# Three PSUM banks instead of two for the hidden activations of the second expert layer, with the search results sharing one bank

### What is the reference?

```python
def _moe2_ref(x, w_gate, w1, w2) -> np.ndarray:
    N, D = x.shape
    E = w_gate.shape[1]
    cap = N // E
    logits = x @ w_gate
    flat = logits.flatten()
    order = np.argsort(-flat)
    assigned = -np.ones(N, dtype=np.int64)
    counts = np.zeros(E, dtype=np.int64)
    for idx in order:
        tok, e = (int(idx) // E, int(idx) % E)
        if assigned[tok] >= 0 or counts[e] >= cap:
            continue
        assigned[tok] = e
        counts[e] += 1
        ...
    out = np.zeros((N, D), dtype=np.float32)
    for e in range(E):
        mask = assigned == e
        h = np.maximum(x[mask] @ w1[e], 0.0)
        out[mask] = h @ w2[e]
```

### Which lines change?

Hidden block number `n` over all experts goes to bank 0, 1 or 6 in turn (before: bank 0 or 1). TensorE may therefore start block `n` once the low part of block `n - 3` is written (before: `n - 2`). Bank 6 held the spread search counts (`any_full`) and the found counts (`count_found`); both move to bank 7, beside the counts of `count` in columns 0 to 15: columns 64 to 79 and 128 to 143. The order of instructions on every engine is the same.

```diff
+HIDDEN = (0, 1, 6)
+ANY0, FOUND0 = 64, 128
...
             def any_full(ph, t):
                 pe.wait_ge(full_ready, STEPS * ph + t + 1)
-                mm(bank[6][:, 0:KSEARCH], onesb[0:E, :], full[:, :], start=True, stop=True).then_inc(any_done, 1)
+                mm(bank[7][:, ANY0:ANY0 + KSEARCH], onesb[0:E, :], full[:, :], start=True, stop=True).then_inc(any_done, 1)
 
             def count_found(ph):
                 pe.wait_ge(found_ready, ph + 1)
-                mm(bank[6][:, 0:2 * E], onesb[:, :], found_part[:, :], start=True, stop=True).then_inc(found_counted, 1)
+                mm(bank[7][:, FOUND0:FOUND0 + 2 * E], onesb[:, :], found_part[:, :], start=True, stop=True).then_inc(found_counted, 1)
...
-                if half == 0 and FC * q + fc >= 2:
-                    pe.wait_ge(hlow_done, FC * q + fc - 1)
+                n = FC * q + fc
+                if half == 0 and n >= len(HIDDEN):
+                    pe.wait_ge(hlow_done, n - len(HIDDEN) + 1)
...
-                        last = mm(bank[fc % 2][:, 0:CAP], w[:, q % 2, c, f], a[:, c, :], start=c == 0 and t == 0, stop=c == KC - 1 and t == 2)
+                        last = mm(bank[HIDDEN[n % 3]][:, 0:CAP], w[:, q % 2, c, f], a[:, c, :], start=c == 0 and t == 0, stop=c == KC - 1 and t == 2)
```

More of the change, by code:

```diff
@@ L1194, in hidden_high @@
                 act.wait_ge(hidden_done, FC * q + fc + 1)
-                nc.scalar.activation(hh2[:, fc, :], bank[fc % 2][:, 0:CAP], ACT.Relu).then_inc(hhigh_done, 1)
+                nc.scalar.activation(hh2[:, fc, :], bank[HIDDEN[(FC * q + fc) % 3]][:, 0:CAP], ACT.Relu).then_inc(hhigh_done, 1)
             def high_parts(r, units):
@@ L1637, in next_digit @@
                 dve.wait_ge(any_done, STEPS * ph + t + 1)
-                chain(red(top[:, :], bank[6][:, 0:KSEARCH], AXX, ALU.max))
+                chain(red(top[:, :], bank[7][:, ANY0:ANY0 + KSEARCH], AXX, ALU.max))
                 chain(ts(digit[:, :], top[:, :].bitcast(I32), (KSEARCH - 1) << DIGIT_AT, None, ALU.bitwise_and))
@@ L1663, in choose @@
                 dve.wait_ge(found_counted, ph + 1)
-                chain(tt(shut_flag[:, :], bank[6][:, 0:E], room_rows[:, :], ALU.is_ge))
+                chain(tt(shut_flag[:, :], bank[7][:, FOUND0:FOUND0 + E], room_rows[:, :], ALU.is_ge))
                 chain(stt(shut_flag[:, :], shut_flag[:, :], -8.0, iota_e8[:, 0, :], ALU.mult, ALU.add))
@@ L1668, in choose @@
                 vec.tensor_copy(eids[:, ph:ph + 1], m1[:, :]).then_inc(eid_ready, 1)
-                tt(slack[:, :], room_rows[:, :], bank[6][:, E:2 * E], ALU.subtract)
+                tt(slack[:, :], room_rows[:, :], bank[7][:, FOUND0 + E:FOUND0 + 2 * E], ALU.subtract)
                 chain(ts(shutting[:, :], iota_e[:, 0, :], m1[:, 0:1], None, ALU.is_equal))
@@ L1738, in hidden_low @@
                 dve.wait_ge(hhigh_done, FC * q + fc + 1)
-                stt(hl2[:, fc, :], bank[fc % 2][:, 0:CAP], 0.0, hh2[:, fc, :].bitcast(F32), ALU.max, ALU.subtract).then_inc(hlow_done, 1)
+                stt(hl2[:, fc, :], bank[HIDDEN[(FC * q + fc) % 3]][:, 0:CAP], 0.0, hh2[:, fc, :].bitcast(F32), ALU.max, ALU.subtract).then_inc(hlow_done, 1)
             def weight_lows(r, units):
```

### Where does the old version spend its time?

The page is one execution under the profiler, slowest core; times in us unless marked ns, Lnnn a source line. Parts: engine busy times, 40 slices in busy tenths (PEclk is TensorE's granted clock), DMA queues, the critical chain, the costliest instruction groups (busy, mean ns, idle before and its releaser), DMA issues.

```text
span 1030.4 us, 21157 instructions
## 1 busy us (share of the span) xinstructions
PE 885.5 (86%) x7011; PEld 721.8 (70%) x7012; DVE 670.9 (65%) x1938; ACT 308.0 (30%) x630; POOL 286.1 (28%) x390
## 2 busy tenths in 40 slices
PE   4899999954499999999999832798989898988998
PEld 3787777743388888888887722677777777777887
DVE  5767574756566666666666668777777778774450
ACT  3554444434322222222222201323232323234331
POOL 5843333201012211221111105060606060606321
PEclk9999998975799999999999955799999999999999
DMA  9895867481501111111110105142424232336120
GB/s 186 120 186 119 163 107 154 106 232 33 173 21 41 41 45 48 41 41 42 43 48 31 25 12 186 57 150 89 144 98 139 98 131 107 120 113 215 72 62 31
DMA packets 46140, 99.75 MB, mean 97 GB/s; under 512 B 7264, under 2 KB 19600, under 8 KB 45952
## 3 DMA queue, kind: packets, MB, share of 16 engines
q1 hardware_dynamic: 27344, 61.64, 21.2%
q0 software_dynamic: 8048, 26.30, 8.6%
q10 hardware_dynamic: 10688, 11.01, 5.3%
HBM read 79.33 MB, written 19.61 MB: 96 GB/s over the span
## 4 chain that ended last, share of the span: by engine, by line
PE 63%; DVE 19%; DMA 6%; issue 5%; POOL 4%; ACT 3%; DVEq 0%; ACTq 0%; POOLq 0%; SPq 0%
PE bank L824 27%; PE bank L967 9%; PE bank L981 8%; DMA q_eye<-in_q 3%; PE bank L732 3%; POOL slot_hot L678 3%; PE bank L713 2%; PE bank L929 2%; PE bank L773 2%; PE bank L852 2%; DVE w_low L1749 2%; PE bank L750 2%; DVE xl L1753 1%; PE bank L722 1%; ACT xh L1105 1%
## 5 line engine op out<-in xcount | busy, mean ns | idle before, releaser
L1492 DVE SCALAR_TENSOR_TENSOR bank<-y,wg 128x512 f32<-128x512 f32 x192 | 126.8, 724 | 4.9 <-ACT y L1185 2.2
L678 POOL TENSOR_SCALAR slot_hot<-iota_l,mlo 128x128 bf16<-128x128 f32 x96 | 72.0, 765 | 197.4 <-DVE mlo L1721 197.4
L967 PE MATMUL bank<-xh,w_high 128*128 128x384 f32 x256 | 91.9, 359 | 20.6 <-DVE hl L1739 13.4
L824 PE MATMUL bank<-w_high,hh 128*128 x192 | 79.3, 413 | 12.7 <-DVE hl L1481 12.7
L824 PE MATMUL bank<-w_high,xh 128*128 (+1 forms) x200 | 83.1, 416 | 6.0 <-DVE gates L1474 3.3
L624 POOL DMA_INDIRECT y_rows<-y,sidx x24 | 24.0, 1001 | 231.0 <-DVE bank L1492 231.0
L967 PE MATMUL bank<-xh,w_low 128*128 128x384 f32 x256 | 86.7, 339 | 0.0
L967 PE MATMUL bank<-xl,w_high 128*128 128x384 f32 x256 | 86.6, 338 | 0.0
L1105 ACT ACTIVATE hh<-bank 128x512 fp32r<-128x512 f32 x48 | 26.1, 596 | 200.2 <-PE bank L852 200.2
L981 PE MATMUL bank<-w_high,hh 128*128 128x512 f32 x192 | 83.1, 433 | 0.0
L824 PE MATMUL bank<-w_low,xh 128*128 (+1 forms) x200 | 80.5, 402 | 0.0
(11 more groups left out here) (313 smaller groups left out, 1901.2 us busy)
## 6 DMA issues: line engine op xcount, KB each, us to landing
w_landed<-in_moe_w SPq DMA_DIRECT2D x16, 2048.0 KB, 10.8
va<-in_v_win SPq DMA_DIRECT2D x16, 585.0 KB, 6.3
raw_w<-in_moe_w SPq DMA_DIRECT2D x4, 2048.0 KB, 12.2
k_raw<-in_k SPq DMA_DIRECT2D x16, 384.0 KB, 9.7
q_eye<-in_q ACTq DMA_DIRECT2D x16, 384.0 KB, 7.2
x_rows<-x ACTq DMA_DIRECT2D x12, 384.0 KB, 12.5
wg<-in_moe_w_gate SPq DMA_DIRECT2D x1, 2048.0 KB, 27.8
x_rows<-x SPq DMA_DIRECT2D x4, 387.0 KB, 8.7
```

The lines of the kernel that those rows point to most:

```text
L678: last = g.tensor_scalar(slot_hot[:, j, :], iota_l[:, :], mlo[:, j:j + 1], None, ALU.is_equal)
L824: last_mm[0] = mm(ps, lhs[a][:, c, :], rhs[b](c), start=c == 0 and t == 0, stop=c == n - 1 and t == 2)
L967: last = mm(bank[fc % 2][:, 0:CAP], w[:, q % 2, c, f], a[:, c, :], start=c == 0 and t == 0, stop=c == KC - 1 and t == 2)
L1492: stt(bank[6 + e % 2][:, :], y[:, 0:DM], 1.0, wg2[:, e, :], ALU.mult, ALU.mult, accum_out=y[:, DM + e:DM + e + 1]).then_inc(l2_out, 1)
```

### How fast was the old version?

| | |
|---|---|
| median of 3 runs | 1034.5 us (1026.83 to 1037.01) |
| the profiled execution | 1032.35 us, span 1030.4 us, mean granted TensorE clock 0.936 |
| TensorE matmul busy | 885.5 us (86%) |
| VectorE busy | 670.9 us (65%) |
| ScalarE busy | 308.0 us (30%) |
| GpSimd busy | 286.1 us (28%) |
| chain that ended last, by engine | PE 63%, DVE 19%, DMA 6%, issue 5% |
| of it, up-projections of layer two (L967) | 9% |
| of it, down-projections of layer two (L981) | 8% |
| second layer, 652 to 1010 us: PE busy / DVE busy | 326.12 us / 249.91 us of 358.00 us |
| granted clock from 692 to 972 us | 1.00 |

### What was predicted before the run?

TensorE and VectorE were taken to bound the second layer's phases in turn, the change acting where VectorE does; 4 us over 7 phases plus about 1 us at the last expert gave 1034.5 to 1029.5 us, range 1022 to 1037 us.

### Did it help?

Change in run time: -0.76%.

The changed kernel takes 1022.8 us (median of 9 runs, 1018.82 to 1029.95) against 1030.59 us for the kernel before in 9 runs beside it (1026.47 to 1037.01). The ratio is 0.9924 with a 95% interval of 0.9899 to 0.9948, so 7.8 us less. The profiled execution has a span of 1021.1 us, after 1030.4 us.

The account below looks back on a forecast made before the run.

Parts of the forecast that it names:

- main mechanism: Second layer: three banks remove nearly all of TensorE's waits for a hidden block's low part, 13.4 us over 12 waits.
- Most of that time isn't on the path: Phase start, 810.6 to 822.8 us: the chain runs on VectorE, passing to TensorE only at the block, a wait of about 1.2 us.
- 0.6 us kept per phase: First count of the next search: it can end near 827.4 us, not 828.07, as VectorE's comparison ending at 826.88 doesn't move.
- The number of phases: Second layer: 7 phases with a search, each keeping about 0.6 us, which is 4 us.
- The 1 us put down for the last expert: Last expert, where no search waits: about 1 us saved.
- The way to the other side: Shifted interleaving puts spreads behind a segment of down-projections: 1.6 us per phase, 7 times, +11 us, to 1046 us; slower chance 0.04.

### Why was the prediction right?

**What was forecast and what came.** The forecast was 1029.5 us from 1034.5 us, that is 5 us less, and within 1%. Measured were 7.8 us less (1022.8 against 1030.59 us, ratio 0.9924, interval 0.9899 to 0.9948), which is within 1% and, by 0.8 us, within the range of 1022 to 1037 us. Direction and main mechanism were right. The time lies 6.7 us below the forecast: 3.9 us because the kernel before itself measured less beside it than in its first three runs, and 2.8 us because the change saved more.

**The main cause.** The kernel is faster because TensorE no longer waits, at the start of each phase, for VectorE's low part of the hidden block two before. In the kernel before, block 6 of an expert stood 1.12 us until VectorE had closed the expert (taken its rows out of the search) and written the low part of block 4; both remaining blocks, and behind them the first count of the next search, came later than they could. With the wait one block older each of the five phases that have both a search and such left-over blocks takes 1.2 us less (49.5 instead of 50.7 us, the last of them 50.0 instead of 51.2 us). With this older wait for blocks 6 and 7 alone the phases were just as short (49.52 to 49.54 us), and with all three banks but the old wait they were back at 50.7 us but for one, and the whole at a ratio of 0.9987 (0.9964 to 1.001). So neither the third bank as a place nor the shared bank of the search does anything measurable by itself. Of the 1.2 us, 0.75 us come from TensorE's earlier start, and 0.44 us from VectorE meeting GpSimd at another moment, as is shown below.

**"Most of that time isn't on the path": right.** The forecast said that of 13.4 us of waiting for low parts only some 5 us would be saved. That wait fell to 1.4 us, and 4.7 us came back as more waiting for the comparison, 28.0 us instead of 23.3 us. The wait of 1.0 us that TensorE has some 8 us earlier in each phase, behind the found counts, was free: a kernel that kept it alone had phases of 49.5 us, and one that removed only it gained nothing (50.70 and 51.16 us in the two phases in which the clock held, against 50.77 and 51.23 us).

**The term that was too small: 0.6 us kept per phase.** It is 1.2 us. The forecast took VectorE's comparison, on which the first count waits, as fixed, and added only what the count can move up to it. First, the count starts 0.77 us earlier in its phase (5.55 us after VectorE's write of `mineb`, which comes once a phase, before, and 4.78 us now): it starts on the first half of the comparison, and the comparison itself moves by 0.1 us, since VectorE had waited some 0.1 us for block 6 there. VectorE reads the spread, the count's answer on all partitions, 0.75 us earlier. So this part was nearly right. Second, 0.44 us came from a place that the forecast did not look at. Right behind that spread VectorE derives the next thresholds while GpSimd writes one-hots (the 0/1 rows that pick an expert's rows), some 0.6 us apiece. In the kernel before, a one-element operation with two SBUF inputs (`known`) took 0.39 to 0.40 us in phases 2 to 6 and the two comparisons 0.83 us; with VectorE 0.6 us earlier against GpSimd they take 0.16 and 0.63 us. With GpSimd's one-hots started only behind these operations `known` took 0.16 us in every search of either kernel, and the stretch from the reading of the spread to the next mark of full experts 3.60 us in both, instead of 4.22 and 3.78 us. And in a kernel whose TensorE waited exactly as before, the one phase in which `known` happened to take 0.16 us was 0.45 us shorter (50.29 us). This part of the gain is luck of alignment: the older wait didn't aim at it, and another edit may lose it again. The Trainium skill, "SBUF — State Buffer", section "Who interferes with whom", says that a VectorE instruction with two SBUF inputs contends with a GpSimd instruction that reads SBUF, and that the order of issue decides who blocks. The trace agrees: 0.40 against 0.16 us for the same instruction, and it is GpSimd that pays in the changed kernel, with 9.81 us instead of 8.76 us for its twelve one-hots, which TensorE doesn't feel: it waits 3.7 us for them in both.

**The number of phases: 7 forecast, 5 found.** Phase 0 and phase 1 have no hidden blocks left over from an earlier expert, so nothing can be saved there (phase 1: 47.71 and 47.64 us). The 1 us put down for the last expert, where no search waits, isn't there: behind phase 7 both kernels take 67.38 us. In phase 7, which has no search but such left-over blocks, the wait for low parts fell from 1.57 to 0.52 us and the phase from 39.29 to 38.57 us, but that phase took 38.6 to 42.5 us over the traces of all seven kernels, with stretches of lower granted clock in some, so no gain is shown there. Too many phases at too small a size nearly cancelled, and that the sum came near is partly luck: 7 x 0.6 + 1 = 5 us were forecast, and 5 x 1.2 = 6.0 us were found in the traces, within the 5.4 to 10.4 us that the interval allows.

**The way to the other side.** The forecast feared that a longer idle stretch would put the spreads behind a segment of down-projections. That didn't happen: in phases 2 to 6 VectorE's waits for the spreads fell from 27.7 to 24.4 us. A nearer danger had no price in it: in a kernel with the older wait only for blocks 0 to 5, two short waits joined to one of 2.3 us, and TensorE's granted clock fell to 0.50 (1.2 GHz) in three of five phases, which made it slower than the kernel before (ratio 1.0044, 1.0027 to 1.006). The changed kernel's idle stretch before the first count is 1.4 us, where the kernel before has none, and its clock stays at 1.00 through phases 2 to 6 of its trace. With GpSimd's one-hots started later, however, the same 1.4 us were followed by a clock of 0.50 in three of five phases, and the spread came 0.3 to 0.9 us later there. So an idle stretch as long as the changed kernel's can be followed by a fall of the clock; why it holds in one kernel and falls in the other stays open.

### What carries over to other kernels?

A wait counts for what moves behind it, not for its length: follow the chain to the next place where the engines meet, and ask what else ends last there. Here a third buffer was worth 1.2 us a phase where VectorE's chain ended on the block, and nothing 8 us earlier, where that chain ran on beside it. After moving an engine in time, look also at what runs beside it at the new time (here GpSimd's one-hots beside VectorE), and whether two idle stretches of TensorE have become one.

### What did the runs show that was not expected?

- Removing one of two waits of TensorE made the kernel slower (1030.62 against 1026.39 us): idle stretches of 1.0 and 1.1 us left the clock at 1.00 in phases 2 to 6; one of 2.3 us in their place was followed by a clock of 0.50 in phases 2, 3 and 5, and not in phases 4 and 6. One of 1.4 us was followed by it in three phases of one kernel and in none of another.
- A one-element VectorE operation took 0.16 or 0.40 us, and two comparisons of 192 elements per partition 0.63 or 0.83 us, by how GpSimd's one-hots (some 0.6 us apiece) lay beside them in time.
- The whole time scatters by some 11 us between executions of one kernel (1018.82 to 1029.95 us for the changed one), and the part ahead of phase 1 took 612 to 622 us in seven traces, while phases 2 to 5 of one trace repeat within 0.06 us.
